# Values of all heads in float32 column tiles and transposes by pairs of heads, in an attention and two-MLP kernel

**Trace summary.** How to read it: one execution, slowest core, us unless ns; L and a number is a source line. 1 busy time by engine, 2 the same in 40 slices (tenths; PEclk the granted TensorE clock), 3 DMA queues, 4 the chain that set the end, 5 groups by cost and what they waited for, 6 DMA issues and landing times.

```text
span 1150.3 us, 17455 instructions
## 1 busy us (share of the span) xinstructions
PE 1121.1 (97%) x6104; PEld 996.5 (87%) x6104; DVE 577.0 (50%) x1132; ACT 555.3 (48%) x1042; POOL 572.5 (50%) x757
## 2 busy tenths in 40 slices
PE   5889999999999999999999999999999999999998
PEld 3469999999999999888888888888888888999998
DVE  6722899982078877610686776002756551000220
ACT  6756767764565766414555565044544340321220
POOL 5739879873666666614553566045434331320220
PEclk9999999999999999999999999999999999999999
DMA  7517766767876666875554566755544446766663
GB/s 245 161 33 270 232 218 223 230 216 256 271 248 226 214 222 204 269 229 199 185 184 141 192 202 209 224 191 198 173 138 153 149 147 193 226 216 214 217 216 123
DMA packets 90150, 231.70 MB, mean 201 GB/s; under 512 B 10704, under 2 KB 28624, under 8 KB 90064
## 3 DMA queue, kind: packets, MB, share of 16 engines
q1 hardware_dynamic: 89920, 230.60, 61.5%
q10 hardware_dynamic: 144, 0.00, 0.0%
HBM read 190.19 MB, written 40.37 MB: 200 GB/s over the span
## 4 chain that ended last, share of the span: by engine, by line
PE 84%; POOL 6%; DVE 5%; issue 1%; ACT 1%; DMA 1%; SPq 1%; DVEq 0%; ACTq 0%
PE ps_m L635 22%; PE ps_m L637 22%; PE ps_m L636 22%; PE ps_x L701 6%; PE ps_s L671 2%; PE ps_s L670 2%; PE ps_x L725 2%; PE ps_x L724 2%; POOL k_lo L1046 2%; POOL p_t L1068 1%; POOL w_sp L1079 1%; DVE p_t L941 1%; DVE nmax L934 1%; DMA w_raw<-weights 1%; PE ps_s L654 1%
## 5 line engine op out<-in xcount | busy, mean ns | idle before, releaser
L635 PE MATMUL ps_m<-x_hi,w_sp 128*128 128x512 f32 (+2 forms) x800 | 301.6, 377 | 1.8 <-DVE x_lo L977 1.3
L637 PE MATMUL ps_m<-x_hi,w_sp 128*128 128x512 f32 (+2 forms) x800 | 295.8, 370 | 0.0
L636 PE MATMUL ps_m<-x_lo,w_sp 128*128 128x512 f32 (+2 forms) x800 | 295.5, 369 | 0.0
L635 PE MATMUL ps_m<-g_hi,w_sp 128*128 128x448 f32 (+2 forms) x560 | 211.5, 378 | 0.0
L637 PE MATMUL ps_m<-g_hi,w_sp 128*128 128x448 f32 (+2 forms) x560 | 207.1, 370 | 0.0
L636 PE MATMUL ps_m<-g_lo,w_sp 128*128 128x448 f32 (+2 forms) x560 | 207.1, 370 | 0.0
L941 DVE SCALAR_TENSOR_TENSOR p_t<-ps_s,thr,p_t 128x576 f32<-128x576 f32 x144 | 116.1, 815 | 120.8 <-ACT p_t L828 107.2
L635 PEld LDWEIGHTS ps_m<-x_hi,w_sp 128*128 128x128 f32 x800 | 150.3, 188 | 18.2 <-issue 2.7
L637 PEld LDWEIGHTS ps_m<-x_hi,w_sp 128*128 128x128 f32 x800 | 150.2, 188 | 18.1
L636 PEld LDWEIGHTS ps_m<-x_lo,w_sp 128*128 128x128 f32 x800 | 150.5, 188 | 15.3
L1085 POOL TENSOR_TENSOR g_lo<-g_raw,g_hi 128x448 fp32r<-128x448 f32 (+2 forms) x80 | 96.2, 1204 | 98.0 <-ACT g_hi L864 97.5
(11 more groups left out here) (64 smaller groups left out, 1643.0 us busy)
## 6 DMA issues: line engine op xcount, KB each, us to landing
w_sp<-scratch SPq DMA_DIRECT2D x238, 512.0 KB, 3.5
scratch<-w_sp SPq DMA_DIRECT2D x68, 512.0 KB, 4.1
w_raw<-weights SPq DMA_DIRECT2D x102, 256.0 KB, 4.2
k_raw<-kt SPq DMA_DIRECT2D x56, 288.0 KB, 3.7
v_raw<-v SPq DMA_DIRECT2D x56, 160.0 KB, 3.1
k_f<-kt SPq DMA_DIRECT2D x8, 288.0 KB, 4.0
out_t<-o_sb SPq DMA_DIRECT2D x8, 256.0 KB, 4.7
out_t<-o_sb SPq DMA_DIRECT2D x8, 224.0 KB, 3.3
```

The costliest lines, as they stand in the source:

```text
L635: nc.tensor.matmul(ps, w_h, x_h, start=first, stop=False)
L636: nc.tensor.matmul(ps, w_h, x_l, start=False, stop=False)
L637: return nc.tensor.matmul(ps, w_l, x_h, start=False, stop=last)
```

**Old kernel.**

| what | value |
|---|---|
| median of the executions | 1150.58 us |
| the profiled execution's own time | 1152.15 us |
| its span in the profile | 1150.3 us |
| TensorE (PE) busy | 1121.1 us, 97% |
| VectorE (DVE) busy | 577.0 us, 50% |
| ScalarE (ACT) busy | 555.3 us, 48% |
| GpSimd (POOL) busy | 572.5 us, 50% |
| transposes (L701 into `ps_x`) | 761 records, 116.8 us |
| granted TensorE clock, mean | 0.997 |

**Task.**

```python
# q, k, v: (4, 8, 576, 64) float32, tau = 0.02
scores = scale * np.matmul(q, k.transpose(0, 1, 3, 2))
thresh = np.max(scores, axis=-1, keepdims=True) - tau
scores = np.where(scores >= thresh, scores, -1000000000.0)
attn = np.exp(scores - np.max(scores, axis=-1, keepdims=True))
attn = attn / (np.sum(attn, axis=-1, keepdims=True) + 1e-09)
x = np.matmul(attn, v)                    # -> (2304 tokens, 512)
# first MLP: 512 -> 2048 -> 512
h = x @ w_in
x = (h * np.tanh(np.log1p(np.exp(h)))) @ w_out
# second MLP: 512 -> 1536 -> 512
g = x @ w_gate
out = (g / (1 + np.exp(-g)) * (x @ w_val)) @ w_out2
```

**Change tried.** Turns (what fills one bank of transposes) belong to a pair of heads instead of a head: a pair's chunks are numbered in one row of 128-query blocks across both heads, each block is transposed once for each of the five key groups, and one copy, on ScalarE or in later tiles on VectorE for every second turn, brings a turn to SBUF in float32. All values are float32 matmuls, each head onto its own 64 output partitions; in tile 0 they are issued key group by key group. The splits of values and transposed weights and the addition of halves are gone; one ScalarE copy per pair (`x_copy`) moves the result. In tile 0 nothing is changed in how the scores are computed, and in the other tiles they stay split. The early weights' low parts go to GpSimd alone (`low_on_vector`).

```diff
-def turns_of(H):
-    n = queries(H)
-    if n == P:
-        return (0, 1, 2, 3), (4,)
-    if n + n % P <= 2 * P:
-        return (0, 1), (2, 3), (4,)
-    return (0,), (1,), (2,), (3,), (4,)
+def blocks_of(J):
+    return 2 * queries(2 * J) // P
+
+def groups_of(J):
+    n = blocks_of(J)
+    return [range(n)] if n <= 4 else [range((n + 1) // 2), range((n + 1) // 2, n)]
+
+def turns_of(J):
+    turns = []
+    for group in groups_of(J):
+        if len(group) <= 2:
+            turns += [(group, (0, 1)), (group, (2, 3)), (group, (4,))]
+        else:
+            turns += [(group, (key,)) for key in range(KC)]
+    return turns
...
+def copied_on_vector(T):
+    return T >= TURN0[ALONE_PAIRS] and T % 2 == 0
...
 def low_on_vector(r):
-    return r % 2 == 1
+    return r % 2 == 1 and r >= W_RING
...
-            if alone:
-                add("SP", 0.8, 2, ("load_qk", H), ...)
-                add("SP", 0.8, 2, ("load_v", H), ...)
+            add("SP", 0.8, 2, ("load_v", H), ...)
+            if whole:
+                add("SP", 0.8, 2, ("load_qk", H), ...)
...
-            def tpose(H, i):
+            def tpose(J, i):
+                group, keys = turns_of(J)[i]
...
-                for c, key in enumerate(turns_of(H)[i]):
-                    for C in chunks_of(H):
-                        keys = p_t[:, C % P_SLOTS, KEY0[key]:KEY0[key] + P]
...
-                        last = nc.tensor.transpose(to[:, c, at:at + P], keys, ident)
+                for c, key in enumerate(keys):
+                    for at, b in enumerate(group):
+                        p = p_t[:, (FIRST[J] + b) % P_SLOTS, KEY0[key]:KEY0[key] + P]
+                        last = nc.tensor.transpose(to[:, c, at * P:(at + 1) * P], p, ident)
...
-            def values(H):
-                e, n = H % 2, queries(H)
-                pe.wait_ge(v_ready, woven(H) + 1)
-                pe.wait_ge(p_lo_ready, turns_before(H + 1))
-                x_wait(USE0[H] + len(turns_of(H)))
-                to = x_bank(USE0[H] + len(turns_of(H)))[:, 0:n]
-                for c in range(KC - 1):
-                    nc.tensor.matmul(to, v_sp[:, e, c, :], p_hi[:, c, 0:n], start=c == 0, stop=False)
-                    nc.tensor.matmul(to, v_sp[:, e, c, :], p_lo[:, c, 0:n], start=False, stop=False)
-                last = nc.tensor.matmul(to, v_sp[:, e, KC - 1, :], p_hi[:, KC - 1, 0:n], start=False, stop=True)
-                last.then_inc(pv_done, 1)
+            def values(J, part):
+                n, p = queries(2 * J), p_of(J)
...
+                if J >= ALONE_PAIRS:
+                    for i in range(len(turns)):
+                        pe.wait_ge(*copied(J, i))
+                    x_wait(USE0[J] + len(turns))
+                    to, keys = x_bank(USE0[J] + len(turns)), range(KC)
...
+                for key in keys:
+                    for e in range(2):
+                        last = nc.tensor.matmul(to[e * DH:(e + 1) * DH, 0:n], v_f[:, (2 * J + e) % SLOTS, key, :],
+                                                p[:, key, e * n:(e + 1) * n], start=key == 0, stop=key == KC - 1)
+                if part == parts(J) - 1:
+                    last.then_inc(pair_done, 1)
...
-            def p_high(H, i):
-            def head_shift(H):
-            def v_high(H):
-            def p_low(H, i):
-            def head_add(H):
-            def v_low(H):
...
+            def x_copy(J):
+                tile, _, _, n, col = piece_of(2 * J)
+                act.wait_ge(pair_done, J + 1)
...
+                from_ps = x_bank(USE0[J] + len(turns_of(J)))
+                act.activation(x_raw[:, J % PAIRS, col:col + n], from_ps[:, 0:n], ACT.Copy).then_inc(x_copied, 1)
```

More of the change, by code:

```diff
@@ new lines, in turns_of, with uses_of @@
+def turns_of(J):
[6 more added lines that the diff above has]
+    return turns
+ALL_PAIRS = PAIRS * len(PIECES)
+ALONE_PAIRS = PAIRS * (LAST_OF[0] + 1)
+ALONE_HEADS = 2 * ALONE_PAIRS
+def uses_of(J):
+    return len(turns_of(J)) + (J >= ALONE_PAIRS)
+CHUNK, FIRST, TURN0, USE0 = [], [], [], []
+for _J in range(ALL_PAIRS):
+    FIRST.append(len(CHUNK))
+    CHUNK += [(_J, b) for b in range(blocks_of(_J))]
+    TURN0.append((TURN0[-1] + len(turns_of(_J - 1))) if _J else 0)
+    USE0.append((USE0[-1] + uses_of(_J - 1)) if _J else 0)
@@ L104, in woven, with heads_in, last_turn, last_chunk @@
+FIRST.append(len(CHUNK))
+TURN0.append(TURN0[-1] + len(turns_of(ALL_PAIRS - 1)))
+ALONE_USES = USE0[ALONE_PAIRS]
+def heads_in(C):
+    J, b = CHUNK[C]
+    n = queries(2 * J)
+    return [2 * J + e for e in range(2) if b * P < n * (e + 1) and (b + 1) * P > n * e]
+def last_turn(C):
+    J, b = CHUNK[C]
+    return J, max(i for i, (group, _) in enumerate(turns_of(J)) if b in group)
+def last_chunk(H):
+    return max(C for C in range(FIRST[H // 2], FIRST[H // 2 + 1]) if H in heads_in(C))
 def woven(H):
@@ L106, in woven, with split, parts @@
     return H - ALONE_HEADS
-def turns_before(H):
-    return TURN0[H] - TURN0[ALONE_HEADS]
-USE = [(H, i) for H in range(HEADS * len(PIECES)) for i in range(uses_of(H))]
+USE = [(J, i) for J in range(ALL_PAIRS) for i in range(uses_of(J))]
+WHOLE_TILES = 1
+WHOLE_HEADS = HEADS * (LAST_OF[WHOLE_TILES - 1] + 1)
+def split(H):
+    return H - WHOLE_HEADS
+def parts(J):
+    return KC if J < ALONE_PAIRS else 1
+def copied_on_vector(T):
+    return T >= TURN0[ALONE_PAIRS] and T % 2 == 0
 def x_place(k):
@@ L162, in unit_end @@
     return ("unit", m, u) + unit_steps(u)[-1]
+KEEP = 2
 def kept_at(u):
-    return u % 2
-RAW = [G for G in range(2 * UNITS) if G // UNITS <= kept_at(G % UNITS)]
+    return u % KEEP
+RAW = [G for G in range(KEEP * UNITS) if G // UNITS <= kept_at(G % UNITS)]
 RAW_AT = {G: r for r, G in enumerate(RAW)}
@@ L213, in attention @@
         alone = tile == 0
+        whole = tile < WHOLE_TILES
         near = 0.15 if alone else 0.5
@@ L241, in attention @@
                     pace = unit_end(UNITS * (tile - 1) + int(PACE * UNITS * (C - first) / (last - first)))
[L242 to L246, removed]
+                ends = []
+                for H in heads_in(C):
+                    ends += [(("q_scaled", H), near), (("q_low", H), near), (("k_low", H), near)]
@@ new lines, in attention @@
+                add("POOL", 0.22, 0, ("eps", C), (("mask", C), 0.1))
+                add("DVE", 0.15, 1, ("recip", C), (("eps", C), 0.1))
+                add("POOL", 0.75, 1, ("norm", C), (("recip", C), 0.1))
+            before = J - (2 if alone else 1)
+            held = ("values", before, parts(before) - 1) if before >= (0 if alone else ALONE_PAIRS) else None
+            turns = turns_of(J)
+            for i, (group, keys) in enumerate(turns):
+                cols = P * len(group) * len(keys)
+                add("PE", 0.1075 * len(group) * len(keys), 1 if alone else 0, ("tpose", J, i),
+                    (("norm", FIRST[J] + group[-1]), near), (self.x_free(USE0[J] + i), near))
+                on, time = ("DVE", 0.00101) if copied_on_vector(TURN0[J] + i) else ("ACT", 0.00084)
+                add(on, 0.17 + time * cols, 4 if alone else 2, ("p_copy", J, i), (("tpose", J, i), 0.3), (held, 0.3))
@@ new lines, in attention @@
+            if alone:
+                for key in range(KC):
+                    ends = [(("p_copy", J, i), near) for i, (_, keys) in enumerate(turns) if key in keys]
+                    add("PE", 1.1 * (n / 600 + 0.02), 0, ("values", J, key), (("load_v", 2 * J + 1), 3.0),
+                        (("x_low", 0, j - 1), near), *ends)
+                add("ACT", 0.17 + 0.00084 * n, 2, ("x_high", 0, j), (("values", J, KC - 1), 0.3))
+                add("DVE", 0.17 + 0.00101 * n, 3, ("x_low", 0, j), (("x_high", 0, j), 0.2))
@@ L273, in attention @@
                 continue
[L274 to L277, removed]
+            ends = [(("p_copy", J, i), near) for i in range(len(turns))]
+            add("PE", 0.2 + KC * (n / 600 + 0.05), 0, ("values", J, 0), (("load_v", 2 * J + 1), 3.0),
+                (self.x_free(USE0[J] + len(turns)), near), *ends)
@@ L278, in attention @@
+            add("ACT", 0.17 + 0.00084 * n, 2, ("x_copy", J), (("values", J, 0), 0.3), (("x_low", tile - 1, j), 0.1))
         if a == LAST_OF[tile] and not alone:
@@ L281, in attention @@
                 y_used = unit_end(UNITS * (tile - 1) + U_O - 1)
-                add("DVE", 0.1 + 0.001 * width, 6, ("x_high", tile, j), (("head_add", HEADS * a + 2 * j + 1), 0.15), (y_used, 0.3))
+                add("DVE", 0.1 + 0.001 * width, 6, ("x_high", tile, j), (("x_copy", PAIRS * a + j), 0.15), (y_used, 0.3))
                 add("POOL", 0.1 + 0.00236 * width, 3, ("x_low", tile, j), (("x_high", tile, j), 0.2))
@@ L466, in build @@
         g_top, _ = sb("g_top", [P, FC1, BANK], F32, over=spot)
-        p_f, _ = sb("p_f", [P, SLOTS, KC, TILES[0]], F32, over=spot)
+        p_f0, _ = sb("p_f0", [P, 2, KC, 2 * TILES[0]], F32, over=spot)
         g_lo, spot = sb("g_lo", [P, FC1, BANK], F32R)
@@ L501, in q_place, with turned, p_of, qk_of @@
```

(89 more changed lines are left out.)

231 lines of the change are left out of this document (81 added, 150 removed).

**Forecast.** TensorE was taken to bound the kernel, busy 1121.1 of 1150.3 us. 1150.6 - 8.8 + 1 - 2 gave about 1141, set at 1142 us with some lost to order; 8 times in 10 between 1135 and 1149.

**Effect.** New time over old: 0.9947, so faster.

The changed kernel took 1144.32 us (median of five, 1144.11 to 1145.34) against 1150.02 us for the kernel before beside it (1149.51 to 1151.51): a ratio of 0.9947, 95% interval 0.9935 to 0.9960, so 5.7 us less. The prediction was 1142 us, between 1135 and 1149.

A forecast was written before the change was run, and what follows sets the result against it.

The forecast's parts named there:

- Transposes, 8.8 us less: Blocks shared by two heads go through TensorE once: 800 transposes become 720, at 0.11 us each, 8.8 us less.
- Values, the same in both forms: Values outside tile 0: about 70 us as float32r before, 69 us as float32 column tiles, so the same cost.
- Starting the float32 values and changing between kinds, 1 us more: Per pair 0.1 to 0.2 us for starting and changing kinds, against one such change fewer: 1 us more.
- the forecast rival: Between other matmuls float32 tiles overlap less, 0.5 us more per pair, 14 us for 28: about 1155 us; slower, chance 0.08.
- Waits, 2 us less: Second head's bank no longer waits 2.0 us for VectorE's sum of halves; with fewer bank turns, 2 us less.
- Start, nothing counted: Tile 0: chunks, transposes, copies same in number; values by key hide a little, value loads come earlier; nothing counted.
- The order of the value loads: Tile 0's start: value loads now stand ahead of the first query loads, set against values by key; nothing counted.

The follow-up runs named there:

- the second profile before: The kernel before, unchanged, run and profiled once more: 1150.33 us.
- a version that had neither the new wait nor the slow matmuls: Changed kernel, its planner placing no woven exponential on ScalarE before tile 0's first mish: 1138.25 us, ratio 0.9886.

**Why the prediction was right, and where its terms were off.**

"Woven" is the attention of tiles 1 to 4, which runs among the MLP matmuls of the tile before; a "visit" is a run of transposes or of value matmuls between matmuls of another kind.

The kernel got 5.7 us faster (ratio 0.9947, 0.9935 to 0.9960) because TensorE, busy for 97% of the span, was given 80 transposes of 128 x 128 fewer, while the new float32 values cost it about what the old split ones had. With those 80 transposes put back the kernel took 1154.2 us, 1.0025 of the time before: 9.0 us, 0.11 us each. A further 2 to 4 us came from an earlier end of tile 0's attention, 3.6 us from waits that went, and 6.4 us were lost again to an order on ScalarE.

**Transposes, 8.8 us less: right.** Transposes by pairs send the block that two heads share through TensorE once. The price of 0.11 us, read from six transposes in 0.58 us and the delay of the matmul behind them, is what the chip showed. The sum of the transposes' own time would have misled (61.8 to 56.6 us, 5.2 us less): the last transpose of a visit makes way for the matmul behind after 0.03 us, and that matmul is 0.087 us late, so with 49 visits fewer part of the gain shows in the other matmuls.

**Values, the same in both forms: right.** Outside tile 0 they took 69.8 us before and 68.9 us after, where 70 and 69 had been estimated from tile 0's rate. By width it is as said, too: four pairs with 128 queries fell from 7.6 to 5.0 us, and four with 448 rose from 14.6 to 15.6 us. This holds only because the two heads' matmuls alternate: two passes, one of each head, take the time of one (0.32 us at 384 queries). Issued head by head the values took 109.2 us and the kernel 1185.2 us.

**Starting the float32 values and changing between kinds, 1 us more: too small for what it named.** The forecast set 0.1 to 0.2 us per pair against one change of kind fewer. Each visit of the new values lengthens the intervals of its two neighbours by 0.2 us together, 5.4 us for 28 pairs; and there was nothing to set against it, since the 56 visits of the old values had cost their neighbours 0.3 us in all. With every visit cut into two the kernel took 9.1 us more, 0.32 us a visit, of which 0.15 us lie inside the visit and are in the 68.9 us already. That is between the estimate and the forecast rival's 0.5 us for each pair. The price hangs on the 64-column form: issued onto all 128 output partitions, the float32 values had none (129.7 us with the matmuls behind them, 129.5 us by their passes alone).

The net was nevertheless close, and that is luck. The four woven stretches, without their waits and the slow matmuls, fell by 6.7 us (197.84 less 3.08 us of waits, 229.71 less 1.11, 241.96 and 235.40 us in the second profile before, against 192.79, 225.72 less 0.57, 241.10 and 235.00 us in a version that had neither the new wait nor the slow matmuls), and the named terms give 8.6 (80 transposes at 0.108 us) + 0.9 - 5.1 = 4.4 us. The other 2.3 us are not settled. The fewer visits to transposes do not hold them: such a visit is 0.081 us short inside and delays the matmul behind by 0.087 us, so 49 visits fewer are worth 0.3 us.

The Trainium skill, "TensorEngine Tiling (Array Packing)", section Key Properties, says that changing the tiling mode drains TensorE. The traces agree: a visit of float32 matmuls in 64-column form among matmuls of full width costs about 0.35 us in its own intervals and its neighbours', and the same values in full-width form cost nothing on top of their passes.

**Waits, 2 us less: right in what went, wrong in the sum.** The wait for the two halves (2.0 us) and most others in front of woven transposes did go; with the order on ScalarE mended, the woven part waits 0.6 us instead of 4.2. The step that failed is that no new wait was looked for. The planner (the code that fixes the order of the steps on every engine) put two exponentials of the woven attention ahead of tile 0's first mish; each function needs its own table, the load took 1.28 us, and TensorE stood still for 3.64 us with both of its banks full. For the 18 matmuls behind that its granted clock was 1.2 GHz instead of 2.4, another 2.8 us. With that order forbidden the kernel took 1138.25 us (ratio 0.9886), without the wait and at full clock. Why the planner chose it is argued, not tested: before, the first woven chunk held queries of two heads and took eight score matmuls, now it needs one head only and takes four. Both began 2.16 us behind the first MLP matmul (at 78.96 and 74.94 us), so the new chunk is ready for its exponential earlier, about when the first mish becomes possible.

The Trainium skill, "ScalarE: Activation LUTs", section What ACT_TABLE_LOAD costs, gives about 1283 ns for the load and a drain of 1380 ns beside it. The load of 1.28 us agrees; the drain does not show here, since the exponential ended at 80.49 us, the load began at 80.50 us and the mish at 81.80 us.

**Start, nothing counted: wrong.** Tile 0's MLP began at 72.6 to 72.8 us instead of 75.0 to 76.8. Values issued by key group leave only 1.5 us of them behind the last copy, instead of 3.45 us: in one piece again the kernel was 4.5 us slower, some of which went with a low clock early in tile 0. And taking the low parts of the first weights off VectorE, which sets the pace of tile 0, is worth 3.1 us. The two do not add: both undone cost 4.0 us, and the MLP then began at 76.95 us, as before the change. The order of the value loads, which the forecast had set against the gain, is worth nothing (1137.91 against 1138.25 us).

So a term of 2.4 to 4 us in favour and one of 6.4 us against were missing. They offset each other in part, and that 1142 came so near to 1144.3 owes something to it; the main term, the transposes, was right in its mechanism and its size.

**What to carry to other kernels.**

Where TensorE is the bound, count its instructions and read the price of one from how far it pushes the next, not from its summed time. When a planner or a hand-made order is fed with new steps, look for the places where the order decides a change of function table or which engine empties a bank first: here one swap was worth as much as the whole change. Copies moved between engines that are half idle were worth nothing here (all of them on ScalarE: 1145.00 us against 1144.32), while splits taken off the engine that sets the pace of the prologue were worth 3.1 us. And the extra time of the matmul behind a visit is no price by itself: compare it with what the visit's last pass gave up.

**What the runs showed of the hardware that had not been expected.**

- Two float32 matmuls onto different halves of the output partitions, issued alternately, run side by side wholly: two passes of 384 queries start in 0.323 us, as long as one pass takes alone, on 64 or on all 128 partitions. Ten matmuls take 3.38 us alternating, 5.36 us head by head (four passes overlap at the change of head) and 6.45 us on all 128 partitions.
- A visit of 64-column float32 matmuls among full-width ones costs about 0.35 us by its intervals, 0.32 us by the run with twice the visits: 0.094 us in front, 0.15 us inside, 0.107 us behind. A visit of full-width float32 matmuls costs nothing on top of its passes (129.7 against 129.5 us for 28 visits), and a transpose costs 0.108 us wherever it stands.
- A single wait of 3.64 us was followed by about 6 us at half clock: 2.8 us on top of the wait.
